# Moving a small write and read-back on the sync queue, and splitting ScalarE's spread of the inverses

**Profile.** One profiled execution on the slowest core, in us unless ns is written; L12 is line 12 of the kernel. 1 busy time (PEld: TensorE's weight loads), 2 busy tenths in 40 slices (PEclk: granted clock), 3 DMA queues, 4 the chain that ended last, 5 costly groups with the idle time before them and its releaser, 6 DMA issues.

```text
span 1011.5 us, 31728 instructions
## 1 busy us (share of the span) xinstructions
PE 916.5 (91%) x13408; PEld 866.1 (86%) x13408; DVE 625.8 (62%) x1087; ACT 478.6 (47%) x1011; POOL 241.4 (24%) x452
## 2 busy tenths in 40 slices
PE   3479789898989889888999999999999999999998
PEld 3368688788988788777899999999999999999998
DVE  7967457566666653556757566574757565565644
ACT  3336455465556554525635344353535344443533
POOL 9567645655467523000000000000000000000000
PEclk9689799899899899999999999999999999999999
DMA  5635564556466442234010000000000000000000
GB/s 159 136 79 126 114 140 113 130 119 146 104 151 163 98 102 56 90 96 152 14 28 1 27 2 27 17 10 26 0 26 0 26 0 26 0 26 14 1 14 14
DMA packets 143039, 64.99 MB, mean 64 GB/s; under 512 B 118940, under 2 KB 130076, under 8 KB 142924
## 3 DMA queue, kind: packets, MB, share of 16 engines
q1 hardware_dynamic: 142924, 63.30, 25.7%
HBM read 45.98 MB, written 17.30 MB: 63 GB/s over the span
## 4 chain that ended last, share of the span: by engine, by line
PE 63%; DMA 11%; DVE 8%; ACT 7%; issue 5%; SPq 2%; POOL 2%; ACTq 0%; DVEq 0%; POOLq 0%
PE acc L1117 6%; DMA dc<-d_scr 5%; PE acc L1118 5%; PE acc L1119 5%; PE px L341 5%; DMA l_scr<-lb 4%; PE mid L1117 4%; PE mid L1118 4%; PE mid L1119 4%; PE bank L1117 3%; PE bank L1118 3%; PE bank L1119 3%; PE pq L403 2%; PE pa L310 2%; PE bank L1150 2%
## 5 line engine op out<-in xcount | busy, mean ns | idle before, releaser
L1383 POOL TENSOR_TENSOR stats<-stats 128x1 f32<-128x1 f32 x24 | 13.2, 550 | 552.6 <-DVE stats L1445 552.6
L1307 ACT ACTIVATE stage<-mid 128x512 f32<-128x512 f32 x96 | 57.1, 595 | 159.0 <-PE mid L1188 159.0
L1470 DVE SCALAR_TENSOR_TENSOR stage<-mid,slopes 128x512 f32<-128x512 f32 x96 | 66.3, 691 | 105.9 <-ACT slopes L1311 105.9
L1117 PE MATMUL acc<-wo_h,act_h 128*128 128x320 f32 x384 | 121.9, 317 | 6.7 <-DVE act_l L1397 6.1
L1118 PE MATMUL acc<-wo_h,act_l 128*128 128x320 f32 x384 | 118.7, 309 | 0.0
L1119 PE MATMUL acc<-wo_l,act_h 128*128 128x320 f32 x384 | 118.4, 308 | 0.0
L1117 PE MATMUL mid<-zT_h,w_h 128*128 128x256 f32 x384 | 108.1, 281 | 4.1 <-DVE zT_l L1397 4.1
L1118 PE MATMUL mid<-zT_h,w_l 128*128 128x256 f32 x384 | 107.8, 281 | 0.0
L1119 PE MATMUL mid<-zT_l,w_h 128*128 128x256 f32 x384 | 107.5, 280 | 0.0
L1311 ACT ACTIVATE slopes<-stage,minus_alpha 128x256 f32<-128x256 f32 x192 | 87.3, 502 | 3.1
L809 POOL TENSOR_TENSOR al<-al,prod 40x512 f32<-40x512 f32 x48 | 61.1, 1273 | 105.9 <-DMA al<-a_features_first 90.5
(11 more groups left out here) (163 smaller groups left out, 2398.5 us busy)
## 6 DMA issues: line engine op xcount, KB each, us to landing
wkb<-wkb_features_first SPq DMA_DIRECT2D x46, 242.5 KB
rvu<-rv_features_first SPq DMA_DIRECT2D x48, 160.0 KB
l_scr<-lb SPq DMA_DIRECT2D x24, 256.0 KB, 4.2
al<-a_features_first SPq DMA_DIRECT2D x48, 80.0 KB
sv<-v_time_first SPq DMA_DIRECT2D x48, 80.0 KB, 3.1
x_scr<-x SPq DMA_DIRECT2D x48, 80.0 KB
out<-y_sb SPq DMA_DIRECT2D x11, 320.0 KB, 2.3
d_scr<-s_x SPq DMA_DIRECT2D x12, 256.0 KB, 2.4
```

The lines of the kernel that those rows point to most:

```text
L1117: pe.matmul(o, left[0], right[0], start=start, stop=False)
L1307: act.activation(neg[q % 2][:], mid[q % 2][:], ACT.Relu, scale=-1.0).then_inc(neg_ready, 1)
L1470: dve.scalar_tensor_tensor(out=act_f[q % 2][:], in0=mid[q % 2][:], scalar=0.0, in1=slope[q % 2][:], op0=ALU.max, op1=ALU.add).then_inc(act ...
```

**Starting point.**

- median of 3 runs: 1006.88 us (1004.3 to 1008.19)
- profiled execution, its own time: 1013.28 us
- span in the profile: 1011.5 us
- TensorE busy: 916.5 us (91%)
- VectorE busy: 625.8 us (62%)
- ScalarE busy: 478.6 us (47%)
- GpSimd busy: 241.4 us (24%)
- chain that ended last, by engine: PE 63%, DMA 11%, DVE 8%, ACT 7%, issue 5%
- of it, DMA dc<-d_scr (the read-back): 5%
- of it, DMA l_scr<-lb (the scores' write): 4%

**Reference program.**

```python
for t in range(S):
    y[:, :, t] = np.einsum('bhd,bhde->bhe', rt, state)
    Sa = np.einsum('bhde,bhe->bhd', state, at)
    state_decay = state * wt[:, :, None, :] - np.einsum('bhd,bhe->bhde', Sa, bt)
    state = state_decay + np.einsum('bhd,bhe->bhde', vt, kt)
...
x = y.transpose(0, 2, 1, 3).reshape(B * S, H * D)
x = _moe_ref(x)    # x @ w_in, softmax-weighted, layer norm, @ w_out  (320 -> 1024 -> 320)
x = _moe2_ref(x)   # x @ w_in, leaky relu with alpha, @ w_out         (320 -> 2048 -> 320)
```

**Modification.**

`d_write` moves from the end of the odd step, ahead of `l_write`, to the next even step, between `l_read` and `d_read`. `spread_d` takes the block columns that it is to do; in an even step ScalarE now does the first two behind the state's copy and the first score copy, and the last two behind the right-hand side and the second score copy. Before, all four came ahead of these.

```diff
@@ sync, step(n)
             if n % 2 == 0 and n + 4 < NG:
                 l_read((n + 4) // 2)
             if n % 2 == 0 and 0 < n < NG - 2:
+                d_write(n // 2 + 1)
                 d_read(n // 2 + 1)
             if n + 8 < NG:
                 load_wkb(n + 8)
@@ sync
             step(n)
             beside(sp, n)
-            if n % 2 == 1 and n + 3 < NG:
-                d_write((n + 3) // 2)
             if n % 2 == 1 and n + 5 < NG:
                 l_write((n + 5) // 2)
@@ scalar
-        def spread_d(p):
+        def spread_d(p, part):
 
             act.wait_ge(d_back[p % 2], use(p, 2, 16))
             wait(act, x_taken, 4 * (2 * p - 2))
             blocks = dd[p % 2][:].rearrange("p k g h t -> p (k g h) t")
-            for b in range(NB):
+            for b in part:
                 act.activation(blocks[:, :, b * SB:b * SB + SB], dc[:], ACT.Copy,
                                scale=in_block[:, b:b + 1]).then_inc(dd_ready, 1)
@@ scalar, prologue
-            spread_d(0)
+            spread_d(0, range(NB))
@@ scalar, step(n)
-            if n % 2 == 0 and n + 2 < NG:
-                spread_d(n // 2 + 1)
             if n + 2 < NG:
                 if n == 0:
                     act.wait_ge(v_set, 3)
                 spread_state(n)
             if front:
                 copy_l(n + AHEAD, 0)
+            inverses = n % 2 == 0 and n + 2 < NG
+            if inverses:
+                spread_d(n // 2 + 1, range(0, 2))
             if n + 1 < NG:
                 take_rhs(n + 1)
             if front:
                 copy_l(n + AHEAD, 1)
+            if inverses:
+                spread_d(n // 2 + 1, range(2, NB))
```

**Outcome.** New time over old: 1.0074, so slower.

The changed kernel took 1013.1 us (median of 24 runs, 1008.05 to 1018.45) against 1007.45 us (24 runs, 998.52 to 1017.73) before: a ratio of 1.0074, 95% interval 1.0051 to 1.0096. The ratio compares fast runs alone and leaves out four slow ones of the kernel before (1013.67 us and more), so it is larger than 1013.1 over 1007.45. The change makes the kernel 0.7% slower. The profiled execution took 1013.95 us.

The account below looks back on a forecast made before the run. The prediction took the attention part to be bound by every second step's wait for the inverses. It added 5 us saved once and 3 us over some eight later pairs, 8 us in all, so 999 us, range 990 to 1009.

Parts of the forecast that it names:

- The chain: Attention part, to near 437 us: every second step waits for the inverses, whose read-back stands behind scores' write and block read.
- The split's saving: ScalarE's spread, each later pair: Horner matmul about 4 us from the read-back's landing, against 6.69 us after the spread's start before.
- The write's cost: Sync queue, some eight later pairs: write directly before the read-back adds about 2.4 us, partly returned; 2.3 us net.
- the overlap with the block read: Read-back in later pairs: the block read no longer overlaps it, which returns part of the write's 2.4 us, leaving 2.3.
- the sum: Whole kernel: 5 us saved once at the start plus 3 us over the later pairs, 8 us, so 999 us.
- the net of a pair: Some eight later pairs: 6.3 us to the Horner product instead of 6.69, saving 0.4 us a pair, 3 us in all.
- 5 us saved once: First pair, near 100 us: scores' write freed from the solve, read-back lands near 109.5, spread no longer at 113.72; 5 us.
- two sized terms: Each later pair: the write adds 2.3 us net; copies during the wait bring Horner from 6.69 to about 4 us.
- The side named for a slower end: Write queues behind block read's packets, lands 2 us later; eight pairs lose 1.6 us each, VectorE starves: 1013 us, chance 0.11.

**Why the prediction was wrong.**

The prediction said 999 us (990 to 1009), 8 us faster; the kernel took 1013.1 us against 1007.45 before. The main cause: the change holds two parts that act on the same chain in opposite ways, and the one that costs is as large as the one that gains. Splitting ScalarE's spread, alone, took the kernel to 984.03 us from 1008.48. Moving the write of the inverses (`d_write`) between the block read (`l_read`) and the read-back (`d_read`), alone, took it to 1033.75 us. Exchanging just the write and the block read in the changed kernel took it to 989.45 us. So the landing of that write, in the chain of every second step, is what made a gain of 24 us a loss of 6 to 7.

**The chain was read rightly.** The prediction said that every second step waits for the inverses, that the read-back would stand one landing later, and that the copies would run during the wait. The changed profile shows just that: in the chain near 170 us, the issue of the block read, 3.65 us of write and 4.03 us of read-back follow each other without a gap.

The read-back reads what the write has written, so it can't be issued before the write has landed. The Trainium skill, "DMA: Bandwidth & Descriptors", section "Two DMAs through the same engine are not ordered", says that the issuing engine has to wait for the first transfer's semaphore before it issues one that reads what the first wrote. The trace agrees: the sync engine waited for this landing 25.6 us in all in the changed kernel, and 3.5 us before, in the prologue and the last pair alone.

**The split's saving was sized a little high.** The prediction had the Horner matmul, the first that uses the spread inverses, 6.69 us behind the spread's start before and 4 after, so 2.7 us nearer in every pair. The 6.69 came from one pair and from its row in the chain, which starts where the work ahead of it ends. TensorE's timeline of the kernel before has the same matmuls start sooner:

```profile
188.65 1.98 PE L341 MATMUL px<-dd,lb 64*64 64x64 f32 x32
```

That is 6.46 us behind the spread. The mean over eight pairs of steps was 6.26 us in that profile (an execution of 1013.28 us) and 6.06 in a second one (1005.87 us), since two pairs of the first and five of the second ran the 32 matmuls in between in less than the 1.93 us of the pair that was read. After the change it was 3.85 us, close to the 4 forecast. The saving was 2.2 to 2.4 us a pair, not 2.7.

**The write's cost was sized a little low.** Forecast were 2.3 us net; measured were 2.5 to 2.6 (8.60 us from block read to spread instead of 6.09 and 5.96). The parts were further off than their sum. The read-back was issued 3.8 us later (4.29 instead of 0.49 us behind the block read), not 2.4, for the write, now directly behind the block read, took 3.8 us to land on the mean, where its old median was 2.4. The read-back itself, from its issue to the spread, then took 4.31 us instead of 5.59. The forecast named the reason, the overlap with the block read: that one's median landing is 3.3 us, so it was over before the read-back went. But it had this give back 0.1 us, not 1.3.

The same page of the Trainium skill, section "Anatomy of one DMA — SWDGE (gpsimd) path", gives a fixed part of about 2.0 us and the bytes divided by 436e3 as the rest, in us, fitted to transfers issued from GpSimd. For 256 KB that is an estimate of 2.6 us. The shortest landing here, 2.1 us, is below it, and the write behind the block read, at 3.1 to 5.0, is above it.

**A stretch was left at nothing.** From the Horner matmul to the next scores' write (`l_write`) the changed kernel took 15.13 us on the mean, where the kernel before took 14.76 and 14.48: 0.4 to 0.65 us more, for which the sum has no term. TensorE is busy in nearly all of it, and its mean granted clock there was 0.88 in the changed kernel, 0.89 and 0.91 in the two profiles before, and 0.97 with the split alone.

**So the net of a pair had the wrong sign: the step that failed.** Forecast were 0.4 us saved a pair, the small difference of two terms over 2 us each, and 3 us in all, beside 5 us saved once. Measured: 33.17 us a pair against 32.77 and 32.12 in two profiles of the kernel before, 0.4 to 1.05 us lost, or 3 to 8 us over eight pairs. The two sized terms make up 0.1 to 0.4 us of this loss, the stretch without a term the rest. An error of some tenths in each term was as large as the answer.

**The 5 us saved once did not last.** The prediction read the sync queue's wait for the solve, until 101.79 us, as the reason for the late scores' write. It let the write of the inverses start there, the read-back follow 2.4 us later and land near 109.5, which is 4.2 us sooner than 113.72, and counted 5. The chain of the changed kernel there (start us, duration us, what):

```profile
98.27 0.62 SPq L206
...
103.36 0.40 SPq L214
...
103.80 3.35 DMA d_scr<-s_x
...
107.22 3.97 DMA dc<-d_scr
```

The scores' write (L206) went 4.0 us sooner than in the first profile before and 3.4 sooner than in the second, and not earlier, because ScalarE's score copies ended only then. But the write of the inverses now stood behind the landing of the scores' write and the block read (L214). It went at 103.80 and not at 101.79, and the spread began at 111.21, only 2.5 us sooner. Of the lead of 4.0 or 3.4 us the eight pairs lose 3.2 or 8.4, and behind them the changed kernel needs 648.6 us to its end instead of 647.1 or 645.5. With the write of the inverses simply placed behind the scores' write, the kernel took 1010.21 us against 1009.57, a ratio of 1.0034 (0.9995 to 1.0073): no gain to be measured.

**The side named for a slower end.** The prediction gave 0.11 to a slower kernel, at 1013 us, if the write landed some 2 us later still, each of eight pairs lost about 1.6 us, the early gain was eaten and the big loads starved VectorE. The time came out so, but in part by luck. Eight times 1.6 us on 1006.9 makes 1019.7 with the early gain eaten, not 1013. The write did land 1.4 us later than counted, but the read-back gave 1.3 back, a pair lost 0.4 to 1.05 us, and VectorE's waits for the big loads rose only to 3.5 us in the whole run, from 1.5 and 2.3.

**What stays open.** The two parts alone add up to 0.8 us lost (25.27 less 24.45), the whole change to 5.65 by the medians and 7.4 by the ratio. The interval of each part is some 6 us to either side, so this difference isn't clear of noise. Nor is it shown why the clock between the Horner matmul and the next scores' write was lower in the changed kernel: it differs by as much between the two profiles of the kernel before, and single pairs of these three profiles lie between 13.1 and 16.4 us there. A write that had landed before the block read was issued, joined with the split spread in one kernel, is the split alone; nothing beyond it was tried.

**What to carry to other kernels.**

When a change moves two things on one chain, price each by itself and test each by itself: here the better half alone gave 24 us. A transfer that another transfer must wait for belongs where its landing is covered by something that must be waited for anyway, not directly before its reader; and a landing is to be priced at its place in the queue, not by its median elsewhere. A forecast that is the difference of two nearly equal terms needs means over all the steps, not one row of each.

**What the runs showed of the hardware.**

A transfer's landing went with what had been issued just ahead of it. The same 256 KB write of the inverses took 2.1 us at its shortest, 2.4 us as the median in its old place, and 3.1 to 5.0 us directly behind the block read. Issued ahead of the block read but behind the scores' write and the loads of `a`, it took 2.6 to 4.05 us, and directly behind the scores' write 3.9 to 5.3.

A wait on TensorE can cost more than its length. The granted clock shows two levels, 1.00 (2.4 GHz) and 0.50 (1.2 GHz). The same 32 matmuls behind the right-hand side, in the kernel before after a wait of 4.15 us (us, busy time and instructions of each engine, PEclk, DMA share, GB/s):

```profile
186.95:188.88 1.93, 1.93 (x36) 1.93 (x38) 1.83 (x4) 0.49 (x2) 1.70 (x4) 0.50 0.18 55
```

and in the changed kernel after a wait of 2.03 us:

```profile
179.98:181.11 1.13, 1.10 (x32) 0.98 (x32) 0.91 (x2) 1.08 (x3) 1.05 (x2) 1.00 0.77 230
```

The lower level can last. The eighth pair of the kernel before, from the Horner matmul to the next scores' write, in its first profile, where TensorE had waited 3.59 us for the right-hand side:

```profile
349.21:364.40 15.19, 15.19 (x379) 14.05 (x378) 8.95 (x17) 7.76 (x19) 5.75 (x15) 0.85 0.19 64
```

and in its second, where it had waited 3.31 us:

```profile
345.49:358.60 13.11, 13.11 (x381) 12.15 (x379) 9.69 (x18) 7.77 (x19) 6.52 (x15) 1.00 0.23 74
```

The same kernel and the same work, with TensorE busy throughout, took 2.1 us longer at a mean clock of 0.85, and the 32 matmuls ahead of it 1.93 us instead of 1.13. So one execution differs from the next, and waits of nearly the same length were followed by either level.

In the means, the move alone, with 2.6 to 2.7 us more to the spread, made the pair 2.8 to 3.4 us longer. The split, with 2.1 to 2.3 us less to the Horner matmul, made it 2.1 to 2.8 us shorter. The granted clock from 85 to 440 us with the split alone:

```profile
85.00:440.00 355.00, 329.05 (x8807) 301.14 (x8801) 239.21 (x387) 202.99 (x458) 171.12 (x355) 0.98 0.53 127
```

and with the write's move alone:

```profile
85.00:440.00 355.00, 299.80 (x8015) 278.25 (x8011) 206.24 (x340) 181.77 (x419) 172.27 (x354) 0.91 0.49 113
```

The Trainium skill, "TensorE: Matmul & The Clock Gate", section "Part 1: The HAM clock gate (the "warmup" mystery)", has the clock at just these two levels. The profiles agree: the two short stretches stand at 0.50 and 1.00, and a mean of 0.91 is a mix of both.
